# Attention by pairs of heads: scores with keys on partitions, and the row maxima of the next pair computed ahead

### What does this kernel compute?

```python
# q, k, v: (4, 8, 576, 64); block = 64
scores = scale * np.matmul(q, k.transpose(0, 1, 3, 2))
mask = block_i >= block_j                       # blocks of 64 positions
scores = np.where(mask, scores, -1000000000.0)
scores = scores - np.max(scores, axis=-1, keepdims=True)
attn = np.exp(scores)
attn = attn / (np.sum(attn, axis=-1, keepdims=True) + 1e-09)
x = np.matmul(attn, v)                          # then (2304, 512)
h = np.maximum(np.maximum(x @ w1, x @ w2), x @ w3)
x = h @ w_out                                   # w1..w3: 512x768
# then, for tokens with x @ w_skip > 0: argmax expert of eight, x + gate * relu(x @ e1) @ e2
```

### What was edited?

The attention works on pairs of heads, which stand on the two halves of the partitions. The scores are computed twice. A first pass has queries on partitions and takes only the product of the high parts, into the two banks of psT, one for each head; VectorE takes the row maxima from it, both heads in one instruction. The maxima of a pair are transposed, copied to nmS, and moved by two DMAs into a row of SH. The second pass has keys on partitions: for each block of keys four products over 64 rows (high by high, high by low, low by high, and a selection matrix by the row of shifts, which subtracts the maximum and applies the mask) go to psS, one bank for each head. ScalarE's exponential of it is at once the stationary side of the value product in float32; V has a column of ones, whose product is the sum. VectorE divides the output of a head by it, and TensorE turns the normalised output of a pair in five transposes. In TensorE's stream the four units of maxima of pair n+1 stand between the units of pair n: unit 0 at the end of the pair before, units 1 to 3 ahead of the last two units of scores, then the transpose of the maxima.

The diff is cut to the tables and the functions that compute; "..." stands for what is left out, and the lines taken away are those of the functions above.

```diff
...
 KEYS = [BLOCK + P * j for j in range(QT)]
...
+NMX = QT + 1
+MAX_UNITS = [[(0, 4, 0, 512, 4)],
+             [(0, 4, 512, 576, 5), (64, 3, 0, 448, 3)],
+             [(0, 2, 0, 320, 2), (320, 1, 0, 192, 1)],
+             [(0, 0, 0, 64, 0)]]
+ST_UNITS = [[(0, 0, 0, 512)],
+            [(0, 0, 512, 576), (64, 1, 128, 576)],
+            [(0, 2, 256, 576), (320, 3, 384, 576)],
+            [(0, 4, 512, 576)]]
+NST = 4
+ST_COL = [0, 512, 1024, 1536]
+ST_LEN = [512, 512, 512, 64]
+KOFF = [0, 576, 1024, 1344, 1536]
+HCOLS = 1600
+VC = HD + 1
+QPAD = BLOCK + SEQ
+KPAD = QT * P
 XC = 192
...
+XP = SEQ // XC
+VALUE_TILES = [(4, 2), (3, 1, 0)]
...
+            def shift_rows(n, t):
+                sp.wait_ge(nm_done, n + 1)
+                for h in range(2):
+                    row = SH[t][h * HD:h * HD + 1, :].rearrange("o (j r) -> o j r", r=P)
+                    sp.dma_start(f32(row), f32(nmS[h * NMX:h * NMX + QT, :])).then_inc(sh_in[t], 16)
+            def pair(n, t, ahead=True, nxt=True, first=False):
+                if ahead:
+                    sp.wait_ge(q_hi, n + 2)
+                    sp.wait_ge(k_hi, n + 2)
+                    sp.wait_ge(q_lo, n + 2)
+                    sp.wait_ge(k_lo, n + 2)
+                    load_qk(n + 3, 1 - t)
+                if nxt:
+                    shift_rows(n + 1, 1 - t)
+                    if not first:
+                        sp.wait_ge(pv_done, 2 * n)
+                    load_v(n + 1, 1 - t)
+                    sp.wait_ge(w_split, n + 1)
+                    load_weights(n + 1)
...
+            def split_q_hi(n, t):
+                loaded = known(pool, 8 * (n - t) + 16)
+                before = known(pool, NST * n - NST)
                 pool.wait_ge(zeroed, NZERO)
...
+                pool.wait_ge(q_in[t], loaded)
                 if not (isinstance(n, int) and n < 2):
...
+                    pool.wait_ge(st_done, before)
+                pool.tensor_scalar(QH[t][:, BLOCK:], qd[t][:], 1.0, 1.0, ALU.mult, ALU.mult).then_inc(q_hi, 1)
+            def split_lo(n, t):
+                done = known(pool, n + 1)
+                pool.wait_ge(zeroed, NZERO)
+                pool.wait_ge(q_hi, done)
+                pool.tensor_tensor(QL[t][:], qd[t][:], f32(QH[t][:, BLOCK:]), ALU.subtract).then_inc(q_lo, 1)
+                pool.wait_ge(k_hi, done)
+                pool.tensor_tensor(KL[t][:, 0:SEQ], kd[t][:], f32(KH[t][:, 0:SEQ]), ALU.subtract).then_inc(k_lo, 1)
+            def split_weights(u):
+                done = known(pool, u + 1)
+                pool.wait_ge(zeroed, NZERO)
+                pool.wait_ge(w_hi, done)
+                pool.tensor_tensor(WL[:, ds(u, 1), :].rearrange("p o n -> p (o n)"), wst[:],
+                                   f32(WH[:, ds(u, 1), :]).rearrange("p o n -> p (o n)"), ALU.subtract).then_inc(w_split, 1)
+            def pair(n, t, ahead=True):
+                split_weights(n)
+                if ahead:
+                    split_q_hi(n + 2, t)
+                    split_lo(n + 2, t)
...
+            def split_k_hi(n, t):
+                act.wait_ge(k_in[t], 8 * (n - t) + 16)
                 if not (isinstance(n, int) and n < 2):
...
+                    act.wait_ge(st_done, NST * n - NST)
+                act.activation(KH[t][:, 0:SEQ], kd[t][:], ACT.Copy).then_inc(k_hi, 1)
+            def exps(n, t, u):
+                if u == 0 and not (isinstance(n, int) and n < 2):
+                    act.wait_ge(pv_done, 2 * n - 2)
+                act.wait_ge(st_done, NST * n + u + 1)
+                probs = PT[t][:, 0:2 * HCOLS].rearrange("p (h c) -> p h c", h=2)[:, :, ST_COL[u]:ST_COL[u] + ST_LEN[u]]
+                bank = 2 * (u % 2)
+                act.activation(probs, psS[:, bank:bank + 2, 0:ST_LEN[u]], ACT.Exp,
+                               scale=float(HD) ** -0.5).then_inc(exp_done, 1)
             def evacuate_x(n, p, t):
...
+                act.wait_ge(xtr_done, n + 1)
+                act.activation(xT[:, ds(p // 2 * XP, XP), ds(p % 2 * 2 + t, 1), :].rearrange("p a o n -> p (o a) n"),
+                               x_flat()[:, 0:SEQ].rearrange("p (a n) -> p a n", n=XC), ACT.Copy).then_inc(xt_done, 1)
+            def pair(n, p, t, turn=True, ahead=True):
+                exps(n, t, 0)
+                if turn:
+                    evacuate_x(n - 2, p - 1, t)
+                exps(n, t, 1)
+                if ahead:
+                    split_k_hi(n + 2, t)
+                exps(n, t, 2)
+                exps(n, t, 3)
...
+            def maxima(n, t, u):
+                dve.wait_ge(m_done, NST * n + u + 1)
+                for col, j, k0, k1, place in MAX_UNITS[u]:
+                    last = dve.tensor_reduce(mx[:, :, place], psT[:, :, col:col + k1 - k0], AX.X, ALU.max, negate=True)
+                last.then_inc(max_done, 1)
+            def combine(n):
+                dve.wait_ge(max_done, NST * n + 2)
+                dve.tensor_tensor(mx[:, :, 4], mx[:, :, 4], mx[:, :, 5], ALU.min).then_inc(comb_done, 1)
+            def shift_out(n, t):
+                dve.wait_ge(nm_turned, n + 1)
+                if not (isinstance(n, int) and n == 0):
+                    dve.wait_ge(sh_in[1 - t], 16 * (n - 1 - (1 - t)) + 32)
+                dve.tensor_copy(nmS[0:2 * NMX, :], psT[0:2 * NMX, 0, P:2 * P]).then_inc(nm_done, 1)
+            def normalise(n, h):
+                dve.wait_ge(pv_done, 2 * n + h + 1)
+                if h == 0 and not (isinstance(n, int) and n == 0):
+                    dve.wait_ge(xtr_done, n)
+                view = psO[:, h, 0:QT * VC].rearrange("p (i c) -> p i c", c=VC)
+                dve.tensor_scalar(sums_eps[:], view[:, :, HD], EPS, None, ALU.add).then_inc(eps_done, 1)
+                dve.wait_ge(eps_done, 2 * n + h + 1)
+                dve.reciprocal(rinv[:], sums_eps[:]).then_inc(rinv_done, 1)
+                dve.wait_ge(rinv_done, 2 * n + h + 1)
+                dve.tensor_tensor(xp[:, :, head_half(h)], view[:, :, 0:HD], rinv[:].unsqueeze(2).to_broadcast([P, QT, HD]),
+                                  ALU.mult).then_inc(norm_done, 1)
+            def split_weights(u):
+                dve.wait_ge(w_in, 16 * u + 16)
+                dve.tensor_copy(WH[:, ds(u, 1), :].rearrange("p o n -> p (o n)"), wst[:]).then_inc(w_hi, 1)
+            def pair(n, t, values=True, nxt=True, ahead=True):
+                if nxt:
+                    maxima(n + 1, 1 - t, 1)
+                split_weights(n)
+                if nxt:
+                    maxima(n + 1, 1 - t, 2)
+                if nxt:
+                    maxima(n + 1, 1 - t, 3)
+                    combine(n + 1)
+                    shift_out(n + 1, 1 - t)
+                if values:
+                    normalise(n - 1, 0)
+                if ahead:
+                    maxima(n + 2, t, 0)
+                if values:
+                    normalise(n - 1, 1)
...
+            def scores_max(n, t, u):
+                if u > 0:
+                    pe.wait_ge(max_done, NST * n + u)
+                else:
+                    pe.wait_ge(q_hi, n + 1)
+                    pe.wait_ge(k_hi, n + 1)
+                    if not (isinstance(n, int) and n == 0):
+                        pe.wait_ge(nm_done, n)
+                for col, j, k0, k1, _ in MAX_UNITS[u]:
+                    masked = j > 0 and k1 == KEYS[j]
+                    end = col + k1 - k0
+                    for h in range(2):
+                        last = pe.matmul(psT[:, h, col:end], QH[t][head_half(h), P * j:P * j + P], KH[t][head_half(h), k0:k1],
+                                         start=True, stop=not masked)
+                    if masked:
+                        for h in range(2):
+                            last = pe.matmul(psT[:, h, end - BLOCK:end], mask_rows[head_half(h), :], mask_vals[head_half(h), :],
+                                             start=False, stop=True)
+                last.then_inc(m_done, 1)
+            def turn_maxima(n):
+                pe.wait_ge(max_done, NST * n + NST)
+                pe.wait_ge(comb_done, n + 1)
+                pe.transpose(psT[0:2 * NMX, 0, P:2 * P], mx[:].rearrange("p h j -> p (h j)"), ident[:]).then_inc(nm_turned, 1)
+            def scores(n, t, u):
+                if not (isinstance(n, int) and NST * n + u < 2):
+                    pe.wait_ge(exp_done, NST * n + u - 1)
+                if u == 0:
+                    pe.wait_ge(q_lo, n + 1)
+                    pe.wait_ge(k_lo, n + 1)
+                for col, kc, q0, q1 in ST_UNITS[u]:
+                    keys = slice(P * kc, P * kc + P)
+                    padded = slice(BLOCK + q0, BLOCK + q1)
+                    for r in range(4):
+                        if u == 0 and r == 3:
+                            pe.wait_ge(sh_in[t], 16 * (n - t) + 32)
+                        for h in range(2):
+                            left, right = ((KH[t][head_half(h), keys], QH[t][head_half(h), padded]),
```

(194 more changed lines are left out.)

305 lines of the change are left out of this document (59 added, 246 removed).

### What did one profiled run look like?

The page is one execution under the profiler, slowest core; times in us unless marked ns, Lnnn a source line. Parts: engine busy times, 40 slices in busy tenths (PEclk is TensorE's granted clock), DMA queues, the critical chain, the costliest instruction groups (busy, mean ns, idle before and its releaser), DMA issues.

```text
span 666.1 us, 13459 instructions
## 1 busy us (share of the span) xinstructions
PE 602.5 (90%) x3686; PEld 516.4 (78%) x3686; DVE 464.9 (70%) x1205; ACT 282.7 (42%) x721; POOL 337.7 (51%) x369
## 2 busy tenths in 40 slices
PE   4888998899989899999999999999999854999994
PEld 3767676667666699899899899899899743777673
DVE  3798989898989512258658648748748754579992
ACT  3676777676767521212211211211211225278651
POOL 6899899989998411112212212212213213268785
PEclk9899999999999999999999999999999985999998
DMA  6244444454444040110100110110111511997810
GB/s 183 79 139 145 148 126 142 139 153 121 147 128 129 19 153 1 51 44 2 64 32 2 57 39 0 47 48 0 38 58 44 241 63 27 339 368 287 328 37 23
DMA packets 31960, 69.77 MB, mean 105 GB/s; under 512 B 9069, under 2 KB 13293, under 8 KB 28736
## 3 DMA queue, kind: packets, MB, share of 16 engines
q1 hardware_dynamic: 30080, 67.04, 29.9%
q0 software_dynamic: 1856, 2.44, 1.2%
HBM read 59.80 MB, written 11.44 MB: 107 GB/s over the span
## 4 chain that ended last, share of the span: by engine, by line
PE 72%; POOL 10%; issue 6%; DVE 5%; DMA 2%; ACT 1%; POOLq 1%; SPq 1%; DVEq 1%; ACTq 0%
PE psS L1265 33%; PE psT L1306 7%; PE psT L1186 6%; PE psT L1345 6%; PE psS L1345 6%; POOL prob L523 4%; PE psS L1306 4%; POOL WL L528 4%; PE psO L1171 4%; PE psS L1151 2%; PE psS L1152 2%; POOL KH L510 1%; DVE WH L875 1%; PE psS L1340 1%; DVE PT L870 1%
## 5 line engine op out<-in xcount | busy, mean ns | idle before, releaser
L577 POOL TENSOR_TENSOR hL<-hmax,hH 128x384 fp32r<-128x384 f32 x36 | 43.8, 1216 | 210.6 <-ACT hH L749 210.6
L1265 PE MATMUL psS<-xsH,WH 128*128 128x384 f32 x432 | 146.2, 338 | 2.2 <-DVE xsL L919 2.0
L1265 PE MATMUL psS<-xsH,WL 128*128 128x384 f32 x432 | 145.1, 336 | 0.0
L1265 PE MATMUL psS<-xsL,WH 128*128 128x384 f32 x432 | 145.1, 336 | 0.0
L523 POOL TENSOR_SCALAR prob<-prob,rinv 128x576 f32<-128x576 f32 (+4 forms) x160 | 102.4, 654 | 21.0 <-DVE rinv L859 20.4
L928 DVE SCALAR_TENSOR_TENSOR dot_junk<-xo,w9b 128x512 bf16<-128x512 f32 x135 | 104.9, 832 | 0.0
L671 ACT ACTIVATE prob<-psS,nmax 128x576 f32<-128x576 f32 (+4 forms) x160 | 82.2, 527 | 44.5 <-DVE nmax L865 44.5
L1186 PE MATMUL psT<-ident,prob 128*128 128x128 f32 x480 | 77.5, 289 | 24.0 <-POOL prob L523 23.3
L1186 PEld LDWEIGHTS psT<-ident,prob 128*128 128x128 f32 x480 | 53.2, 144 | 49.8 <-DVE PT L870 25.1
L1265 PEld LDWEIGHTS psS<-xsH,WH 128*128 128x128 f32 x432 | 81.4, 188 | 3.0 <-issue 2.2
L1265 PEld LDWEIGHTS psS<-xsL,WH 128*128 128x128 f32 x432 | 81.5, 189 | 0.2
(11 more groups left out here) (163 smaller groups left out, 1073.9 us busy)
## 6 DMA issues: line engine op xcount, KB each, us to landing
raw<-wexp SPq DMA_DIRECT2D x24, 1024.0 KB, 5.9
kd<-kT SPq DMA_DIRECT2D x64, 144.0 KB, 2.9
qd<-qT SPq DMA_DIRECT2D x64, 144.0 KB, 2.9
wst<-wpack SPq DMA_DIRECT2D x16, 384.0 KB, 3.2
out<-xo SPq DMA_DIRECT2D x18, 256.0 KB, 2.1
x_rows<-xo SPq DMA_DIRECT2D x18, 256.0 KB, 2.3
vd<-v_main SPq DMA_DIRECT2D x32, 128.0 KB, 2.0
w9b<-w SPq DMA_DIRECT2D x1, 2304.0 KB, 9.0
```

The costliest lines, as they stand in the source:

```text
L1265: last = pe.matmul(psS[:, m, 0:TB], w_up(wb, m, kc, j), xb[:, kc, :], start=(kc == 0 and r == 0), stop=(kc == DC - 1 and r == 2))
```

### How long did it take before?

| | before |
|---|---|
| median of 3 runs | 668.82 us |
| profiled execution | 667.9 us, span 666.1 us |
| PE, DVE, ACT, POOL busy | 602.5, 464.9, 282.7, 337.7 us |
| attention, the stretch up to about 232 us | PE 9.21 us busy in its last 12 |
| dense layer with routing, 245 to 530 us | PE 283.23 of 285 us busy |
| experts, 530 to 666 us | PE 107.78 of 136 us busy |

### What was expected?

TensorE becomes the bound: scores and maxima 5.5, values 4.3, turns 0.8, waits 1.6, so 12.2 us a pair. That is 1.1 less, times 16 is 18; the start gives back 4: 668.8 - 14 = 655 us, range 634 to 682.

### Faster or slower?

New time over old: 1.2055, so slower.

| | before | after |
|---|---|---|
| median | 668.88 us (4 runs, 666.0 to 669.03) | 808.66 us (4 runs, 799.13 to 820.41) |
| profiled execution | 667.9 us, span 666.1 us | 808.29 us, span 806.5 us |
| first product of the dense layer starts at | 230.42 us | 363.09 us |
| from there to the end | 435.7 us | 443.4 us |

The ratio is 1.2055, with a 95% interval of 1.1945 to 1.2165; like every ratio here it leaves out executions more than 1.5% above the fastest of their kernel, here the one of 820.41 us. Executions of this kernel differ from each other by more than those of before. Of the 140.4 us that the span grew, 132.7 lie ahead of the dense layer.

The account below looks back on a forecast made before the run.

Parts of the forecast that it names:

- The value products: Value products in the attention: 60 short instructions a pair with full weights, about 0.07 us each, 4.3 us.
- The overlap of the row halves: Products 64 rows deep, alternating between the array's two halves, overlap: scores and maxima cost about 5.5 us instead of 8.
- Scores and maxima of a pair: TensorE's 12,800 columns of transposed scores and 4,224 for the maxima: about 5.5 us a pair if row halves overlap.
- The strongest danger named: Row halves do not overlap: a pair costs 14.2 us or more, kernel about 685 us; slower by over 0.5%: 0.22.
- The relief of the other engines: Per pair of heads, GpSimd falls to about 5.3 us, VectorE to 8, ScalarE to 5; TensorE becomes the bound.
- The waits: TensorE's waits, 1.6 us a pair: turning x waits for the second normalisation; shift rows take a DMA of some 2 us.
- a longer start: Start of the attention: more memsets and a whole pass of maxima first give back about 4 us.

### Why was the prediction wrong?

The forecast was 655 us, faster, with a range of 634 to 682; the kernel takes 808.66 us.

**The main cause is the clock of TensorE, and it was no term of the sum.** The forecast priced every instruction at the full clock of the profile before. In the changed kernel's profiled execution 10 of 14 counted pairs of heads ran mostly or wholly at 1.2 GHz and took 24.7 us on average, and 4 ran at 2.4 GHz and took 14.8: 10 x 9.9 = 99 us. With nothing changed but the columns that each value instruction streams, 100 in place of 65 with the additional ones thrown away, and the places of the results in PSUM, the kernel took 698.77 us, the same 14 pairs took 14.9 us on average with a single short dip of the clock, and 110 us of the loss of 140 were gone, 96.9 of them in those 14 pairs. With 65 columns at these same places it took 803.37 us, with 82 columns 762.29. What TensorE did before each fall was not idling: it was busy 13.59 of the 14.8 us before the one and 12.07 of the 13.3 us before the other, with a longest wait of 1.2 us, and the kernel before has waits of 1.3 us at full clock. What in the stream made the clock fall is not shown; that it cost 110 us is. The Trainium skill's page "TensorE: Matmul & The Clock Gate", section "HAM oscillation — how this bites in real kernels", explains such a fall by idle gaps between bursts of matmuls. The trace differs in this: here the stream has no long gap, and more columns in the same instructions keep the clock up.

**The value products were mis-sized at full clock too.** The forecast said about 0.07 us for each of 60 instructions, 4.3 us a pair. They take 0.12 us: with 100 columns 16 in 1.96, 14 in 1.74, 30 in 3.42, together 7.1 us, and 16 with 65 columns take 1.93. The time is nearly the same for 65, 82 and 100 columns, so the moving side doesn't set it; what all three share is the load of 128 columns of float32 weights before every one. The weight loads of a block of 65-column value products are busy 3.25 of 3.30 us at full clock and 5.50 of 5.50 us at half. That fits the load as what sets the pace; no run changed the weights alone. With V as the weights, 64 columns wide and in 32 instructions, and with the sums of the probabilities and the division by them left out, the value products took 3.8 us a pair. So turning the product round, with the probabilities as weights, costs 3.3 us of TensorE's time a pair, of which about 2.4 reached the length of a pair at full clock (14.6 us against 12.2, the rest turned into waits for maxima and shift rows). With V as the weights the dense layer started at 227.50 us, 28.8 earlier than with the 100 columns and 2.9 earlier than in the kernel before. The forecast named no source for its 0.07 us. The old transposes, float32 instructions with 128 columns of weights and 128 moving, started 0.10 us apart in the kernel before; by them alone the 60 instructions would have come to 6 us. The Trainium skill, same page, section "LDWEIGHTS (loading the stationary operand)", has the load go by the number of columns of the weights, and an estimate by that page of the Trainium skill is 107 ns for 128 of them. The trace comes close to it at full clock, with 0.11 to 0.12 us from start to start (30 in 3.42 us), but at half clock the step was 0.21 us.

**The overlap of the row halves was right.** Two 448-column products, one for each head, take 0.20 us together, as long as one took before. Scores and maxima of a pair come to 5.7 us at full clock in the kernel with 100 columns (1.4 for the first unit of each, 2.0 for the second units, 0.6 for the third unit of maxima, 1.7 for what is left of both), against 5.5 forecast. That it came so close is in part luck: the forecast counted 4,224 columns of maxima, and the diff's table has 3,200 a pair for VectorE and, with 512 of mask, 3,712 for TensorE. The strongest danger named, that the halves would not overlap, did not come; by the forecast's own terms it would have made a pair 12.2 + 2.5 = 14.7 us, not 14.2.

**The relief of the other engines was right and brought nothing.** GpSimd works 5.25 us a pair (forecast 5.3), VectorE 6.5 (8), ScalarE 4.4 (5). TensorE became the bound as foreseen, and a pair at full clock costs 7.1 + 5.7 + 0.7 for the turns + 1.2 of waiting = 14.7 us, more than the 13.4 before. With the clock held by the additional columns, the kernel is still 4.4% slower than before.

**The waits were about right.** Forecast 1.6 us a pair; the turn of x waits 1.24 us for the second normalisation, which stands behind a 1.23 us maximum in VectorE's stream, and the shift rows from the DMA kept TensorE waiting 0.5 us in the whole run.

**Start and end.** The forecast gave 4 us for a longer start. The first score product of the attention proper starts at 20.27 us, and the prologue before it is a chain of maxima with TensorE idle 1.3 to 1.4 us at each; before, scores start at 7.45 and the first transposes at 13.80 us. With 100 columns the second split of weights stands at 39.73 us against 31.71, so the start costs 8.0 us. The 14 pairs from there to the last split cost 21.1 more (14.93 us each against 13.42). The stretch from the last split to the dense layer is 3.3 shorter, because the last pair's value products stand inside the dense layer's first block; there they take 6.5 us against 2.0 for the last head of before, which is most of the 5.0 us by which that part is longer (440.7 us against 435.7). Together that is the 30.9 us by which the kernel with 100 columns is longer than the one before.

What stays open: why the clock falls, and what part the 64-row products and the short 64-column ones have in it. With two thirds of the value products left out the kernel took 707.53 us and the clock was still at half for most of the attention (pairs of 16.7 us against 11.6), so 60 narrow value instructions a pair are not needed for it, and no run separated the other parts. Nor was a kernel measured that keeps V as the weights and also computes the sums.

### What carries over to other kernels?

Price an instruction by its weights as well as by its moving columns: a float32 value instruction with 128 columns of weights costs 0.12 us here whether 65, 82 or 100 columns follow, and with the wide side moving the products took 3.8 us a pair in place of 7.1 (without the column of sums). A TensorE that reads over 90% busy isn't sure of its full clock: here it lost half of it for 10 of 14 pairs, and that cost 110 of the 140 us, more than any instruction that was added. When TensorE is the engine that a rewrite loads, look at the clock row and at start-to-start times first. Streaming additional columns behind the useful ones and throwing them away is a cheap test, and here it was worth 110 us.

### What did the runs show of the hardware that was not expected?

- More work made the kernel faster: 808.66 us with 65 columns per value instruction, 762.29 with 82, 698.77 with 100, with equal time per instruction at full clock.
- The clock fell with TensorE busy 91 to 92% of the stretch before and a longest wait of 1.2 us, and it stayed down for up to 170 us (195 to 365 us) although TensorE was busy 98% of each pair (24.76 of 25.20 us).
- The granted clock's row said 1.00 from 20 to 85 us while 512-column passes started 0.43 us apart, the step of 1.2 GHz (0.23 at 2.4 GHz); from 88 us on row and steps agree. The mean clock of 0.847 for the run therefore hides some of the loss.
- The step of the value instructions, with 128 columns of float32 weights each, nearly doubled at half clock as well, from 0.12 to 0.21 us.
- With 20 value instructions a pair in place of 60, and 65 columns each, the clock was at half for most of the attention all the same (707.53 us, 16.7 us a pair against 11.6).
